# Loading q and k in natural layout and transposing them on TensorE in an attention and mixture-of-experts kernel

## What was changed

q and k stay as (batch, head, position, d) in DRAM and are loaded with positions on the partitions, four DMAs for each tensor and pair in place of one. TensorE transposes each tile of both heads into `misc` (columns 128 to 383, which otherwise hold only the small remainder product in a pair's last step), and ScalarE and VectorE make high and low parts from there. `misc` is free for the next step once the low part is made. The lists of parts, the semaphores and the loads follow.

```diff
--- before.py
+++ after.py
@@ -180,8 +180,8 @@
         rows_own = [buf(f"rows_sb{i}", [P, S]) for i in range(3)]
         dist_sb = buf("dist_sb", [P, DISTW])
         bias = [buf("bias0", [P, QT, 2, S])]
-        q_all = [buf(f"q_all{i}", [P, QT * P])[:, 0:S] for i in range(NQK)]
-        k_all = [buf(f"k_all{i}", [P, QT * P])[:, 0:S] for i in range(NQK)]
+        q_nat = [buf(f"q_nat{i}", [P, QT, 2 * D]) for i in range(NQK)]
+        k_nat = [buf(f"k_nat{i}", [P, QT, 2 * D]) for i in range(NQK)]
         k_hi, k_lo, q_hi, q_lo = ([buf(f"{x}{i}", [P, S], F32R) for i in range(2)] for x in ("k_hi", "k_lo", "q_hi", "q_lo"))
         bias.append(buf("bias1", [P, QT, 2, S]))
         x_sb = [buf(f"x_sb{i}", [P, QT, 2 * D]) for i in range(2)]
@@ -219,6 +219,7 @@
         v_in = [sem(f"v_in{i}") for i in range(NV)]
         first_in = [sem(f"first_in{t}") for t in range(QT)]
         bias_in = [sem(f"bias_in{i}") for i in range(2)]
+        prep_done = sem("prep_done")
         hi_done = sem("hi_done")
         lo_done = sem("lo_done")
         score_done = [sem(f"score_done{c}") for c in range(2)]
@@ -234,7 +235,7 @@
         x_done = sem("x_done")
         x_out = [sem(f"x_out{i}") for i in range(2)]
 
-        q2, k2 = (a.rearrange("b h d s -> (b h d) s") for a in (q, k))
+        q3, k3 = (a.rearrange("b h s d -> (b h) s d") for a in (q, k))
         v2 = v.rearrange("b h s d -> (b h s) d")
         x4 = x_dram[0:TOK, :].rearrange("(b s) (c e) -> b c s e", b=NB, e=2 * D)
 
@@ -260,12 +261,17 @@
 
             return 0 if t == QT - 1 else LAST + t * P
 
-        PARTS = [[("k", 0, 0, 2 * P)],
-                 [("k", 2 * P, 2 * P, 2 * P)],
-                 [("k", MAIN, MAIN, LAST), ("q", 0, MAIN, LAST), ("q", LAST, 0, P)],
-                 [("q", LAST + P, P, 2 * P)],
-                 [("q", LAST + 3 * P, 3 * P, P)]]
-        NP = len(PARTS)
+        PIECES = [[("k", 0, P), ("k", 1, P)],
+                  [("k", 2, P), ("k", 3, P)],
+                  [("k", 4, LAST), ("q", 4, LAST), ("q", 0, P)],
+                  [("q", 1, P), ("q", 2, P)],
+                  [("q", 3, P)]]
+        PARTS = [[("k", 0, 2 * P, P)],
+                 [("k", 2 * P, 2 * P, P)],
+                 [("k", 4 * P, LAST, P), ("q", 0, LAST + P, P + LAST)],
+                 [("q", LAST + P, 2 * P, P)],
+                 [("q", LAST + 3 * P, P, P)]]
+        NP = len(PIECES)
         NEEDED = [3, 4, 4, 5, 5]
         EARLY = {14: 0, 17: 1, 20: 2, 23: 3, 26: 4}
         REM = P + P
@@ -308,9 +314,12 @@
 
             def load_qk(g):
                 i = g % NQK
-                rows_of = slice(head(g) * D, (head(g) + 2) * D)
-                for to, src in ((k_all, k2), (q_all, q2)):
-                    sp.dma_start(to[i], src[rows_of, :]).then_inc(qk_in[i], 16)
+                for c in range(2):
+                    for nat, src in ((k_nat, k3), (q_nat, q3)):
+                        cols = slice(c * D, (c + 1) * D)
+                        sp.dma_start(nat[i][:, 0:QT - 1, cols],
+                                     src[head(g) + c, 0:MAIN, :].rearrange("(t p) d -> p t d", p=P)).then_inc(qk_in[i], 16)
+                        sp.dma_start(nat[i][0:LAST, QT - 1, cols], src[head(g) + c, MAIN:S, :]).then_inc(qk_in[i], 16)
 
             def load_v(g):
                 sp.dma_start(v_nat[g % NV][:, :, :],
@@ -347,7 +356,7 @@
             load_bias(1)
             for g in range(PAIRS_A + 1):
                 if real(g + 2):
-                    sp.wait_ge(lo_done, NP * (g + 1))
+                    sp.wait_ge(prep_done, NP * (g + 1))
                     load_qk(g + 2)
                 if g and g % NB == 0 and g + NB < PAIRS_A:
                     for c in range(2):
@@ -449,6 +458,16 @@
                     last = values(g, slot, bank, at, slice(MAIN, S))
                 last.then_inc(rem_done, 1)
 
+            def prepare(g, r):
+                if r == 0:
+                    pe.wait_ge(qk_in[g % NQK], 128 * (g // NQK + 1))
+                at = P
+                for x, tile, m in PIECES[r]:
+                    nat = (k_nat if x == "k" else q_nat)[g % NQK]
+                    last = nc.tensor.transpose(misc[:, at:at + m], nat[0:m, tile, :], id_sb[0:m, 0:m])
+                    at += m
+                last.then_inc(prep_done, 1)
+
             def turn_out(p, tile, bank, at):
                 if tile == 0:
                     pe.wait_ge(o_read, p + 1)
@@ -462,6 +481,8 @@
                 pg, pt = (g, t - 1) if t else (g - 1, QT - 1)
                 if real(pg):
                     pe.wait_ge(mid_read, QT * pg + pt + 1)
+                if real(pg + 1):
+                    pe.wait_ge(lo_done, NP * (pg + 1) + pt + 1)
                 if pt == QT - 1 and real(pg - 1):
                     pe.wait_ge(rem_read, pg)
                 if turn_of(pg, pt):
@@ -475,7 +496,13 @@
             pe.wait_ge(w2_in, 16 * GQ)
             for s in range(SETS):
                 bias_set(s)
-            pe.wait_ge(id_in, 16)
+                if s in EARLY:
+                    r = EARLY[s]
+                    if r:
+                        pe.wait_ge(lo_done, r)
+                    else:
+                        pe.wait_ge(id_in, 16)
+                    prepare(0, r)
             for g, t in STEPS:
                 n = g * QT + t
                 if real((n + 1) // QT):
@@ -499,6 +526,8 @@
                     last = turn_prob(pt_b, (j - MID - 1) * P, n, j)
                 last.then_inc(ptb_done, 1)
                 misc_free(g, t)
+                if real(g + 1):
+                    prepare(g + 1, t)
                 if turn_of(g, t):
                     turn_out(*turn_of(g, t), misc, TURN_AT)
                 if t == QT - 1 and real(g - 1):
@@ -546,11 +575,10 @@
                                      scale=rows_scale[:, s:s + 1]).then_inc(acc_read, 1)
 
             def high(g, r):
-                if r == 0:
-                    act.wait_ge(qk_in[g % NQK], 32 * (g // NQK + 1))
-                for x, to, at, size in PARTS[r]:
-                    dst, src = (k_hi, k_all) if x == "k" else (q_hi, q_all)
-                    last = nc.scalar.activation(dst[g % 2][:, to:to + size], src[g % NQK][:, at:at + size], ACT.Copy,
+                act.wait_ge(prep_done, NP * g + r + 1)
+                for x, to, size, at in PARTS[r]:
+                    dst = (k_hi if x == "k" else q_hi)[g % 2]
+                    last = nc.scalar.activation(dst[:, to:to + size], misc[:, at:at + size], ACT.Copy,
                                                 scale=1.0 if x == "k" else SCALE)
                 last.then_inc(hi_done, 1)
 
@@ -620,13 +648,13 @@
             def low(g, r):
                 i = g % 2
                 dve.wait_ge(hi_done, NP * g + r + 1)
-                for x, to, at, size in PARTS[r]:
-                    cols, of = slice(to, to + size), slice(at, at + size)
+                for x, to, size, at in PARTS[r]:
+                    cols = slice(to, to + size)
                     if x == "k":
-                        last = nc.vector.tensor_tensor(k_lo[i][:, cols], k_all[g % NQK][:, of], k_hi[i][:, cols].bitcast(F32),
+                        last = nc.vector.tensor_tensor(k_lo[i][:, cols], misc[:, at:at + size], k_hi[i][:, cols].bitcast(F32),
                                                        ALU.subtract)
                     else:
-                        last = nc.vector.scalar_tensor_tensor(out=q_lo[i][:, cols], in0=q_all[g % NQK][:, of], scalar=SCALE,
+                        last = nc.vector.scalar_tensor_tensor(out=q_lo[i][:, cols], in0=misc[:, at:at + size], scalar=SCALE,
                                                               in1=q_hi[i][:, cols].bitcast(F32), op0=ALU.mult, op1=ALU.subtract)
                 last.then_inc(lo_done, 1)
 
@@ -2010,8 +2038,7 @@
 
     nc = bacc.Bacc("TRN2", target_bir_lowering=False, num_devices=1)
     arrays, io = {}, {}
-    laid_out = {**inputs, "q": inputs["q"].swapaxes(2, 3), "k": inputs["k"].swapaxes(2, 3)}
-    for name, a in {**{n: np.ascontiguousarray(x) for n, x in laid_out.items()}, **shape_constants()}.items():
+    for name, a in {**{n: np.ascontiguousarray(x) for n, x in inputs.items()}, **shape_constants()}.items():
         arrays[f"in_{name}"] = a
         io[name] = nc.dram_tensor(f"in_{name}", a.shape, mybir.dt.from_np(a.dtype), kind="ExternalInput").ap()
     io["out"] = nc.dram_tensor("out_0", (TOK, DM), F32, kind="ExternalOutput").ap()
```

## The computation

```python
scores = scale * np.matmul(q, k.transpose(0, 1, 3, 2))          # q, k: (4, 8, 576, 64)
psi_rel = np.log1p(np.abs(rel)); psi_i = np.log1p(np.maximum(pos[:, None], 1.0))
bias = np.maximum((psi_rel / psi_i)[..., None] @ w1 + b1, 0.0) @ w2
scores = scores + bias.transpose(2, 0, 1)[None]
scores = scores - np.max(scores, axis=-1, keepdims=True)
attn = np.exp(scores)
attn = attn / (np.sum(attn, axis=-1, keepdims=True) + 1e-09)
x = np.matmul(attn, v)                                           # -> (2304, 512) tokens
h = x @ moe_w_in;  x = (h - np.tanh(h)) @ moe_w_out              # dense block
# routed block: argmax of softmax(x @ w_gate), out = gate * (relu(x @ w1[e]) @ w2[e])
```

## Where the time went without the edit

| | |
|---|---|
| median of 3 runs | 1081.8 us (1080.45 to 1082.73) |
| profiled execution | 1080.45 us, its span 1078.7 us |
| PE busy | 1037.8 us (96%) |
| DVE busy | 680.2 us (63%) |
| ACT busy | 626.1 us (58%) |
| granted TensorE clock, mean | 0.989 |
| q and k loads | 16 each of 288 KB, 4.3 us (q) and 3.5 us (k) from issue to landing |
| v loads | 16 of 288 KB, 3.1 us from issue to landing |

### One profiled run, no edit

How to read it: one execution, slowest core, us unless ns; L and a number is a source line. 1 busy time by engine, 2 the same in 40 slices (tenths; PEclk the granted TensorE clock), 3 DMA queues, 4 the chain that set the end, 5 groups by cost and what they waited for, 6 DMA issues and landing times. The chain is left out here.

```text
span 1078.7 us, 19176 instructions
## 1 busy us (share of the span) xinstructions
PE 1037.8 (96%) x6642; PEld 819.0 (76%) x6642; DVE 680.2 (63%) x1544; ACT 626.1 (58%) x1331; POOL 91.2 (8%) x134
## 2 busy tenths in 40 slices
PE   5879999999999999999999999999999999999995
PEld 2246666666665899999999999999987888888884
DVE  7967777777787796656657657668753452631410
ACT  6977777777787676655556556556631442622321
POOL 0000000000000000000100100001021331331311
PEclk9999999999999999999999999999989999999998
DMA  6772252431503430000000100201115351531110
GB/s 215 263 243 57 56 177 68 165 84 51 167 24 103 166 108 30 1 30 30 31 1 30 31 1 30 79 30 47 48 40 191 127 200 39 198 110 40 36 47 25
DMA packets 69043, 92.14 MB, mean 85 GB/s; under 512 B 25035, under 2 KB 36683, under 8 KB 68939
## 3 DMA queue, kind: packets, MB, share of 16 engines
q1 hardware_dynamic: 63706, 79.32, 22.5%
q0 software_dynamic: 4192, 11.07, 3.1%
q10 hardware_dynamic: 1056, 0.61, 0.2%
HBM read 66.19 MB, written 25.73 MB: 85 GB/s over the span
## 5 line engine op out<-in xcount | busy, mean ns | idle before, releaser
L985 PE MATMUL score<-dl_xt,dl_weights 128*128 128x384 f32 x1152 | 220.6, 339 | 0.0
L985 PEld LDWEIGHTS score<-dl_xt,dl_weights 128*128 128x128 f32 x1152 | 201.9, 188 | 5.0
L563 ACT ACTIVATE at_prob<-at_neg,at_negmax 128x576 f32<-128x576 f32 (+1 forms) x160 | 123.8, 774 | 52.7 <-DVE at_negmax L644 43.6
L1149 ACT ACTIVATE dl_val<-score 128x384 f32<-128x384 f32 x96 | 47.1, 491 | 145.6 <-PE score L985 144.9
L1239 DVE SCALAR_TENSOR_TENSOR dl_sq<-dl_sq,dl_val 128x384 f32<-128x384 f32 x96 | 53.5, 557 | 111.6 <-ACT dl_sq L1151 111.5
L644 DVE CUSTOM_DVE_ANT_0 at_neg<-score,at_bias 128x576 f32<-128x576 f32 (+1 forms) x160 | 113.9, 748 | 5.6 <-PE score L412 5.3
L1764 PE MATMUL o_acc<-dl_weights,ex_ht_hi 128*128 128x512 f32 (+1 forms) x336 | 108.9, 405 | 1.9 <-DVE ex_ht_lo L1855 1.9
L1733 PE MATMUL score<-dl_weights,ex_xt_hi 128*128 128x512 f32 x336 | 107.3, 401 | 1.4 <-DVE ex_xt_lo L1855 1.4
L427 PE MATMUL o_acc<-at_prob_t,at_v_nat 128*64 128x512 f32 (+1 forms) x320 | 85.7, 616 | 1.2 <-DVE at_o_sb L672 1.2
L1448 POOL DMA_INDIRECT slot_dram<-slot_rows,slot_i x18 | 18.1, 1006 | 750.4 <-DVE slot_i L1320 746.0
L420 PEld LDWEIGHTS pt_b<-id_sb,at_prob 128*128 128x128 f32 (+1 forms) x320 | 32.4, 141 | 63.2 <-ACT at_prob L563 47.8
(11 more groups left out here) (214 smaller groups left out, 2123.5 us busy)
## 6 DMA issues: line engine op xcount, KB each, us to landing
dl_raw<-in_moe_w SPq DMA_DIRECT2D x12, 1024.0 KB, 7.0
ex_raw_b<-in_moe_w SPq DMA_DIRECT2D x8, 1024.0 KB, 6.3
at_bias<-bias_dram SPq DMA_DIRECT2D x3, 2304.0 KB, 10.1
bias_dram<-at_prob SPq DMA_DIRECT2D x20, 288.0 KB, 2.1
at_k_all<-in_k SPq DMA_DIRECT2D x16, 288.0 KB, 3.5
at_q_all<-in_q SPq DMA_DIRECT2D x16, 288.0 KB, 4.3
at_v_nat<-in_v SPq DMA_DIRECT2D x16, 288.0 KB, 3.1
bias_dram<-at_rows_sb SPq DMA_DIRECT2D x16, 288.0 KB, 3.7
```

What stands on the lines that cost most here:

```text
L563: nc.scalar.activation(prob[n % 2][0:m, c, :], neg[c][n % 2][0:m, :], ACT.Exp, bias=negmax[c][n % 2][0:m, 0:1], scale=-1.0, accum_out=tota ...
L985: last = nc.tensor.matmul(h_ps[m % NHB][:, 0:CN], w[f // KT][:, k, fc], x[c % 2][:, k, :], start=k == 0 and n == 0, stop=k == KT - 1 and n ...
L1149: nc.scalar.activation(val[m % 2][:, :], h, ACT.Square).then_inc(act_step, 1)
```

## Expected

TensorE was taken to bound the attention stage. About +19 us on it (transposes 16.5, somewhat less for 64-row ones, groups and waits 4) and 1 to 2 us for loads made +20 us: 1102 us, range 1093 to 1111.

## Measured

Run time went up by 1.6%.

The changed kernel takes 1099.4 us (median of 4 runs, 1097.21 to 1099.6), the kernel before 1081.16 us (median of 4). The ratio is 1.0157, with a 95% interval of 1.0143 to 1.0171: about 17 us slower (it is taken from the means of 9 runs after and 13 before; the medians just named lie 18.2 us apart). The profiled execution took 1098.72 us, with a span of 1097.0 us.

What follows compares the result with a forecast made beforehand.

Steps and rivals of the forecast that it cites:

- TensorE sets the pace there: Attention stage: TensorE is the limiting engine, busy 99.72 us of 100 at full clock, VectorE 77.51 and ScalarE 74.79.
- strongest rival: Attention steps: new transposes fill 0.36 us a step of true waiting, time stays about 1081 us; within 0.2% given 0.03.
- The price of a transpose: Attention steps: 150 more transposes on TensorE at 0.11 us each, 16.5 us, some less because 30 have 64 rows.
- the opening of a group with its extra wait: Attention stage: each of 75 steps opens one group more and waits once more, estimated 0.05 us each, 4 us.
- the late start of the bias stores: Ahead of the first bias store: 4,608 pieces take about 6.7 us to issue; row buffers absorb most, leaving 1 to 2 us.
- 19 us on TensorE: TensorE's sum: 16.5 us for transposes, some less for 64-row ones, and 4 us for groups and waits, about +19 us.

## Review

### Why the prediction was right

Forecast were 1102 us, in a range from 1093 to 1111, and 0.95 for slower. Measured were 1099.4 us, 17 us or 1.6% slower.

**The main cause is TensorE's own time for 150 more transposes in a stage where it has hardly a gap.** With the transposes alone added to the kernel before, reading the identity and with nobody waiting for them, the attention stage took 309.3 us, for 293.7 before and 310.1 with the change. Issuing each of them twice added 14.3 us more. Over twelve pairs in the middle of the stage, a pair took 17.51 us before, 18.67 with the change, 18.66 with the transposes alone and 19.65 with each issued twice. The step of the prediction that TensorE sets the pace there, busy 99.72 of 100 us, held. Its strongest rival, that 0.36 us a step before the next scores were true waiting which the new work would fill, fell with it.

**The price of a transpose.** The prediction took 0.11 us from the distance of starts, not the 0.27 us that the profile gives as duration. Measured over the stage it was 0.095 us, with a fifth of them of 64 rows and cheaper, and 0.11 us for full ones in the timeline. With 0.27 us the same sum would have been 40 us. The Trainium skill, page "TensorE: Matmul & The Clock Gate", section "Part 4: PE-mode transpose", gives about 275 ns for a transpose inside a kernel and says that latency is most of it. The trace agrees with the figure, 272 ns of duration, and starts 0.11 us apart fit the second half.

**The term that was mis-sized** is the opening of a group with its extra wait: 0.05 us a step was assumed, 4 us in all. The stage grew by 16.4 us, of which a bare second set of transposes costs 14.3, so 2.1 us are left for it and everything else. In the middle pairs it was 0.17 us a pair, 0.03 us a step, and it stands in the one step with 64-row tiles (0.25 us, of which the next step gives 0.1 back). The extra wait for the low part never held TensorE up in the attention steps: in the order of VectorE's program the low part comes ahead of the output scaling that TensorE waited for already, and the pairs take as long with the transposes alone, which have no such wait. What the sum left out is that TensorE did have some waits to fill: the pair in whose steps the last new transposes stand took 18.11 us before, with 0.6 us of waiting in it, and so grew by only 0.56 us, not by 1.16.

**The loads went the other way.** The prediction charged 1 to 2 us for the late start of the bias stores: 6.7 us of issue, 2.4 us to spare before the first store, and row buffers for most of the rest. The q and k loads took 7.5 us more of issue, but the three loads of v behind them took 2.34 us together in place of 5.04, and the first store went out 2.5 us later (15.95 us, for 13.41), not 4.3. The row buffers absorbed that: from the start of the first bias matmul to that of the last it is 51.4 us in the kernel before and 51.3 us with the loads alone.

What the prediction did not see is the other end of the same transfers. In the kernel before, TensorE's first bias matmul waited for the DMA of w2's weights; with the loads changed these weights landed within 3.4 us of issue in place of 5.2, about when ScalarE's features were ready. The run with the loads alone shows that the smaller pieces of q and k do this (3.4 us too); that they take turns sooner with the weights on the DMA engines is the likely reason, and not shown. TensorE starts at 9.45 us in place of 10.34, and the stage ends 1.1 us earlier. With the loads alone the kernel took 1080.38 us, no difference (0.9974 to 1.0003), so this microsecond is seen in the traces and not in the totals. The Trainium skill, page "DMA: Bandwidth & Descriptors", section "Why small descriptors are slow (HBM only)", puts the overhead of a 256-byte piece at 27%. The trace neither needs nor refutes it: the queue's share of the 16 engines' time went from 22.5% to 23.1%, far from a limit.

**Not foreseen** is the end: in the profiled execution it stretched from 19.9 to 23.4 us. Of that, 0.75 us is a longer wait ahead of the last tile's first matmul, 1.56 us a stop of TensorE right behind it, and 1.2 us a longer stretch at the lower clock level, 5.9 us in place of 3.0. Adding 88 instructions of TensorE at the start of the kernel before brought out a stop of 1.47 us at the same matmul, with nothing of the change in it. So the stop goes with where TensorE's code lies or when it runs, not with the transposes as such; its cause, and that of the other 2 us, stay open.

In all, the forecast of +20 us stands on the right cause, and part of its closeness is luck. It had 19 us on TensorE where the attention stage grew by 16.4, and about 1.5 us for the loads where the stage ahead got 1.1 us shorter; the end, which it did not have, made up 3.5 us of that in the profiled execution. With the end as it was before, the span of that execution would have grown by about 15 us.

### What to carry to other kernels

Where TensorE has no gaps, a transpose costs the distance of starts in a row of them (0.11 us for 128x128 float32 here), neither its printed duration nor nothing; count them, multiply, and look for waits only afterwards. A layout that the host can give for nothing is worth that sum. Loads in small pieces, a pair ahead of their use, cost nothing here and were no reason against a layout, but the first loads of a program can delay the small constants that the first stage waits for.

To find what a hand-over costs, compare the period of the steps in the middle of a stage, not only the totals: here 18.66 and 18.67 us show that it cost nothing, where the totals of single traces differ by a microsecond or two for other reasons.

### What the runs showed of the hardware

- Matmul passes of 32 rows and one column, each with its weight load, took 0.22 us each (46 in 9.96 us, at full clock). One such float32 matmul is two passes, 0.43 us, four times a full 128x128 transpose in a row.
- A change in the number of TensorE's instructions can go with a stop in a stage far away: 88 instructions at the start, and 1.47 us of stop at the last tile, a thousand microseconds later. A whole program's time carries such differences of a microsecond or more beside the effect looked for.
- With 2304-byte rows split into 256-byte pieces, the loads issued behind them took less time to issue: three loads of v 2.34 us in place of 5.04. The weights of w2, on another queue, landed within 3.4 us of issue in place of 5.2, in time for a start 0.9 us earlier.
- The granted clock in the first 11.9 us of the attention stage was 0.86 in the kernel before and 0.71 in one with only the 88 instructions more. The first pair of heads took 19.21 us there, for 18.64; the later ones took the same.
